# The phase carried from chunk to chunk: a second matmul into the same bank in place of a transfer and two POOL instructions

## The chip, the cores and the metric

The kernel runs on one core of a Trainium2 chip, in one launch. The metric is the device time of one execution in microseconds, the median of several. Engines are named as in the profile: PE is TensorE's matmuls and PEld its weight loads, DVE is VectorE, ACT is ScalarE, POOL is GpSimd, SP is SyncE, which issues the transfers.

## The reference

Gated linear attention with complex decays over 4 x 8 heads, 768 steps and 48 channels, then a mixture of eight experts and a second feed-forward part on the 3072 rows. Only the first concerns the change:

```python
B, H, S, D = q.shape                       # 4, 8, 768, 48
mag = np.sqrt(a_re * a_re + a_im * a_im)
scale = np.minimum(mag, 0.999) / (mag + 1e-06)
a_re_n, a_im_n = (a_re * scale, a_im * scale)
for t in range(S):
    ar, ai = (a_re_n[:, :, t, :, None], a_im_n[:, :, t, :, None])
    new_re = ar * S_re - ai * S_im
    new_im = ar * S_im + ai * S_re
    kv = np.einsum('bhd,bhe->bhde', k[:, :, t], v[:, :, t])
    S_re, S_im = (new_re + kv, new_im)
    y[:, :, t] = np.einsum('bhd,bhde->bhe', q[:, :, t], S_re)
```

## The kernel before

The program has three parts that follow each other at barriers: attention (0 to about 295 us in the profiled execution), routing and experts, and the second feed-forward part (from about 645 us). The change lies in `gated_attention`.

**Tiles.** The 768 steps are cut into 6 chunks of 128. A tile is one chunk of one batch, 128 steps on the partitions and 8 x 48 = 384 channels, so there are 24 tiles; tile n is chunk n // 4 of batch n % 4. Elementwise work handles two tiles at once, a pair j (tiles 2j and 2j + 1). The chunk before the one of pair j belongs to pair j - 2.

**What is computed.** The product of the decays up to a step is magnitude and phase. The log magnitude of each step (`logr`, L498, VectorE) and its phase (`phi`, an arctangent, L303, ScalarE) are summed over the chunk's steps by a matmul with a triangular matrix each: `causal` for the magnitude (L610, into bank `psL`) and `causal_turn`, which also divides by 2 pi, for the phase (L606, into bank `psT`). These two matmuls are `gates(n)`. ScalarE rounds the turns (`turn`, L253), VectorE takes the rounded from the sum (`frac`, L445; it holds the negative of the fraction), ScalarE makes sine and cosine of it (L311, L315), and VectorE multiplies q and k with them (`parts`, L455). TensorE turns these (L538, L544), multiplies them to scores (L554), which VectorE masks (`mask`, L370), then makes the outputs from the state and the masked scores (L571, L575); VectorE copies them (`copy_y`, L392), TensorE turns them back (L584), VectorE copies x out (`copy_x`, L400, L401), ScalarE squares it (L260).

**The carried phase.** Magnitude starts anew in every chunk, since the state takes the decay; phase does not, so the phase at the end of the chunk before must be added. SP sends row 127 of `frac` to a one-partition tile `carry` (L198), POOL multiplies it with minus 2 pi (L359) and adds it to row 0 of `phi` (L363), each on 1 x 768 elements. The triangular sum then holds it in every step. This is done for pairs 2 to 11, ten times.

**Order.** Each engine has its own hand-written instruction order, tied by semaphores. There are 15 rounds (`it` 0 to 14). In round `it` the front work (gates' inputs) is for pair it, the middle work (turns, decays, parts) for pair it - 1, the back work (scores, outputs) for pair it - 2. Here a round is counted from its first ScalarE instruction L276 to the next round's. TensorE has two slots a round. Each turns q and k, makes the state update L594, the other half of the scores of the tile before, the turn back, then one gate, then the outputs of the tile before and half of the scores. The gate of the first slot, called the first gate here, is for tile 2 it - 1; that of the second slot, the second gate, is for tile 2 it. TensorE's wait for the masks comes just ahead of scores L554 and of outputs L571/L575. POOL has, per round, the state updates L344, the tangent L354, and the two instructions of the carry behind them.

Of the kernel before, what the change touches and what calls it, by code (L numbers as in the profile page):

```python
# [11 lines left out]
ACT = mybir.ActivationFunctionType  # L12
# [3 lines left out]
P = 128  # L16
# [16 lines left out]
def gated_attention(nc, q, k, v, a_re, a_im, emb, tau, x_rows, ident, router, flag, xo, x_out, load_weights):  # L33
# [35 lines left out]
    with ExitStack() as ctx:  # L69
# [20 lines left out]
        turn, frac = sb("turn", pair), sb("frac", pair)  # L90
        carry = sb("carry", [1, 2, 2 * DM])
# [22 lines left out]
        s_carry, s_dec = ([sem(f"{n}_loaded{i}") for i in range(2)] for n in ("carry", "decay"))  # L114
# [5 lines left out]
        phi_done, scaled, carried = sem("phase_done"), sem("carry_scaled"), sem("carry_added")  # L120
# [38 lines left out]
        def _(sp):  # L159
# [29 lines left out]
            for it in range(ROUNDS):  # L189
# [4 lines left out]
                if m is not None and m + 2 < NP:  # L194
                    sp.wait_ge(f_done, 2 * m + 2)
                    if m >= 2:
                        sp.wait_ge(carried, m - 1)
                    sp.dma_start(carry[:, m % 2], frac[P - 1:P].rearrange("p u c -> p (u c)")  # L198
                                 ).then_inc(s_carry[m % 2], 16)
# [30 lines left out]
        def _(act):  # L230
# [37 lines left out]
            for it in range(ROUNDS):  # L268
# [37 lines left out]
                if m is not None:  # L306
                    act.wait_ge(f_done, 2 * m + 2)
                    act.activation(turn[:], frac[:], ACT.Abs).then_inc(abs_done, 1)
                    if m >= 1:
                        act.wait_ge(k_done, 2 * m)  # L310
                    act.activation(wave[:, :, :, 1].rearrange("p u h d -> p (u h) d"),  # L311
                                   frac[:].rearrange("p u (h d) -> p (u h) d", h=H), ACT.Sin,
                                   scale=-TWO_PI).then_inc(sn_done, 1)
                    act.wait_ge(abs_done, m + 1)
                    act.activation(wave[:, :, :, 0].rearrange("p u h d -> p (u h) d"),  # L315
                                   turn[:].rearrange("p u (h d) -> p (u h) d", h=H), ACT.Sin,
                                   scale=-TWO_PI, bias=half_pi[:]).then_inc(cs_done, 1)
# [9 lines left out]
        def _(pool):  # L327
# [3 lines left out]
            pool.memset(causal_turn[:], 1.0 / TURN).then_inc(scaled, 1)  # L331
            pool.wait_ge(scaled, 1)
# [15 lines left out]
            for it in range(ROUNDS):  # L348
# [8 lines left out]
                if f is not None and f >= 2:  # L357
                    pool.wait_ge(s_carry[f % 2], (f // 2) * 16)
                    pool.tensor_scalar(carry[:, f % 2], carry[:, f % 2], -TURN, None, ALU.mult).then_inc(scaled, 1)  # L359
                    pool.wait_ge(scaled, f)  # L360
                    pool.wait_ge(phi_done, f + 1)
                    row = phi[0:1].rearrange("p u c -> p (u c)")
                    pool.tensor_tensor(row, row, carry[:, f % 2], ALU.add).then_inc(carried, 1)  # L363
# [3 lines left out]
        def _(dve):  # L367
# [70 lines left out]
            def frac_turns(n):  # L438
                dve.wait_ge(n_done, n + 1)
                j = n // 2  # L440
                if j >= 1:
                    dve.wait_ge(sn_done, j)
                    if j - 1 + 2 < NP:
                        dve.wait_ge(s_carry[(j - 1) % 2], ((j - 1) // 2 + 1) * 16)
                dve.scalar_tensor_tensor(frac[:, n % 2], turn[:, n % 2], ROUND, psT, ALU.subtract,  # L445
                                         ALU.subtract).then_inc(f_done, 1)
# [84 lines left out]
        def _(pe):  # L531
# [66 lines left out]
            def gates(n):  # L598
                j, u = n // 2, n % 2
                if j >= 2:  # L600
                    pe.wait_ge(carried, j - 1)
                else:
                    pe.wait_ge(phi_done, j + 1)
                if n > 0:
                    pe.wait_ge(f_done, n)
                pe.matmul(psT, causal_turn[:], phi[:, u], start=True, stop=True).then_inc(th_made, 1)  # L606
# [1124 lines left out]
```

## Time and profile before

| what | us |
|---|---|
| median of 3 timed executions | 973.83 (973.51 to 973.84) |
| the profiled execution, its time | 972.39 |
| its span | 970.70 |
| PE busy in it | 849.3 (88%) |
| DVE busy | 466.8 (48%) |
| ACT busy | 382.3 (39%) |
| POOL busy | 168.6 (17%) |
| of which attention (0 to 295): PE, DVE, ACT, POOL | 234.8, 206.1, 202.1, 91.9 |
| mean granted TensorE clock in attention, experts, last part | 0.93, 0.99 (420 to 645), 0.98 |

### The profile page before, as it was taken

To read this page: it belongs to the slowest core of one execution; us is meant where nothing else is said; L and a number is where in the kernel's file an instruction comes from. 1 tells how busy PE (TensorE), PEld (TensorE's weight loads), DVE (VectorE), ACT (ScalarE), POOL (GpSimd) and SP (SyncE) were. 2 spreads that over 40 slices of the span, in tenths; PEclk is the share of its full clock that TensorE was granted. 3 is DMA by queue.
4 is the path that set the end of the run, shared out by engine and by line. 5 is a ranking of instruction groups with operands and counts; after the bars stand their busy time and mean duration, and the time that the engine had idled before them with its cause. 6 is when DMAs were issued, how large, how long until landed. Compare 5 with 4: busy or idle time off the path is not lost. (4 is left out here: it accounts for less than half of the span.)

```text
span 970.7 us, 15469 instructions
## 1 busy us (share of the span) xinstructions
PE 849.3 (88%) x5233; PEld 749.4 (77%) x5234; DVE 466.8 (48%) x713; ACT 382.3 (39%) x606; POOL 168.6 (17%) x200
## 2 busy tenths in 40 slices
PE   1578989889891399999999999939999999999997
PEld 0367788778781389999999999827888888888886
DVE  4677878777656556265455633325322222222211
ACT  5777677777733044244433412113222221212111
POOL 3223334433300312222222222100000000000000
PEclk9798999998995599999999999979999999999999
DMA  9645556565430163454244411010101010100000
GB/s 180 117 72 122 100 100 120 118 157 139 107 108 18 30 244 96 162 178 142 69 165 143 138 42 41 18 52 30 33 17 49 17 49 16 49 8 25 8 25 33
DMA packets 171874, 80.96 MB, mean 83 GB/s; under 512 B 146292, under 2 KB 164604, under 8 KB 171816
## 3 DMA queue, kind: packets, MB, share of 16 engines
q1 hardware_dynamic: 167848, 68.00, 26.7%
q0 software_dynamic: 3968, 12.19, 3.7%
q8 instruction: 36, 0.59, 0.3%
q14 instruction: 22, 0.18, 0.1%
HBM read 64.38 MB, written 15.77 MB: 83 GB/s over the span
## 5 line engine op out<-in xcount | busy, mean ns | idle before, releaser
L1528 PE MATMUL fbank<-yT,wc 128*128 128x512 f32 x972 | 227.3, 392 | 3.1 <-DVE wc L1613 1.5
L1528 PEld LDWEIGHTS fbank<-yT,wc 128*128 128x128 f32 x972 | 181.0, 188 | 41.3 <-DVE wc L1613 2.5
L1091 PE MATMUL ebank<-w_part,xT 128*128 x558 | 136.2, 398 | 0.4 <-issue 0.4
L1120 PE MATMUL ebank<-w_part,hidT 128*128 x744 | 134.9, 336 | 1.2 <-DVE hidT L1198 1.2
L1120 PEld LDWEIGHTS ebank<-w_part,hidT 128*128 128x128 f32 x744 | 130.5, 188 | 3.8 <-issue 1.5
L1091 PEld LDWEIGHTS ebank<-w_part,xT 128*128 128x128 f32 x558 | 103.3, 190 | 21.6 <-issue 1.0
L1162 ACT ACTIVATE hidT<-ebank 128x512 fp32r<-128x512 f32 x62 | 33.8, 595 | 157.5 <-PE ebank L1105 157.5
L1514 PE MATMUL fbank<-wo,hm 128*128 128x384 f32 x432 | 81.4, 342 | 4.0 <-DVE hm L1593 2.2
L1600 DVE TENSOR_TENSOR top<-fbank,top 128x512 f32<-128x512 f32 x36 | 24.9, 692 | 122.9 <-PE fbank L1528 122.9
L1514 PEld LDWEIGHTS fbank<-wo,hm 128*128 128x128 f32 x432 | 77.4, 191 | 6.9 <-ACT ob L1555 2.7
L554 PE MATMUL bank<-QT,KT 96*128 96x128 f32 x384 | 58.7, 300 | 22.8 <-DVE score L370 21.2
L554 PEld LDWEIGHTS bank<-QT,KT 96*128 96x128 f32 x384 | 50.3, 204 | 29.8 <-issue 20.8
L1555 ACT ACTIVATE ob<-fbank 128x384 f32<-128x384 f32 x24 | 11.8, 491 | 139.3 <-PE fbank L1514 139.3
L1211 DVE TENSOR_SCALAR yb<-ebank,slot_gate 128x384 f32<-128x384 f32 x31 | 19.1, 617 | 87.5 <-PE ebank L1120 87.5
L1562 ACT ACTIVATE top<-fbank 128x512 f32<-128x512 f32 x36 | 21.5, 598 | 94.6 <-PE fbank L1528 94.6
L1182 DVE TENSOR_TENSOR w_part<-wbuf,w_part x14 | 47.0, 3355 | 13.5 <-ACT w_part L1147 13.5
L1603 DVE TENSOR_TENSOR top<-fbank,top 128x512 f32<-128x512 f32 x36 | 24.9, 692 | 47.2 <-PE fbank L1528 47.2
L1198 DVE TENSOR_TENSOR hidT<-ebank,hidT 128x512 fp32r<-128x512 f32 x62 | 40.0, 686 | 9.7 <-ACT hidT L1162 9.7
L1191 DVE TENSOR_SCALAR hid<-ebank 128x512 f32<-128x512 f32 x31 | 21.4, 690 | 48.2 <-PE ebank L1091 48.2
L1147 ACT ACTIVATE w_part<-wbuf x14 | 39.1, 2793 | 0.1
L575 PE MATMUL bank<-score,vt 128*48 128x128 f32 x384 | 36.6, 276 | 2.5 <-DVE score L370 2.5
L606 PE MATMUL bank<-phi,causal_turn 128*128 128x384 f32 x48 | 23.0, 566 | 17.3 <-ACT phi L303 17.3
(211 smaller groups left out, 1261.6 us busy)
## 6 DMA issues: line engine op xcount, KB each, us to landing
wbuf<-in_moe_w_dram SPq DMA_DIRECT2D x16, 1536.0 KB, 8.4
are<-in_a_re_dram SPq DMA_DIRECT2D x24, 192.0 KB, 3.3
aim<-in_a_im_dram SPq DMA_DIRECT2D x24, 192.0 KB, 3.6
qt<-in_q_dram SPq DMA_DIRECT2D x24, 192.0 KB, 3.5
kt<-in_k_dram SPq DMA_DIRECT2D x24, 192.0 KB, 3.5
vt<-in_v_dram SPq DMA_DIRECT2D x24, 192.0 KB, 3.5
x_rows<-xo SPq DMA_DIRECT2D x24, 192.0 KB, 2.4
yt<-y_rows SPq DMA_DIRECT2D x6, 768.0 KB, 4.7
```

The costliest lines, as they stand in the source:

```text
L554: ins = pe.matmul(psS[:, h], KT[:, n % 2, h0 + h], QT[:, n % 2, h0 + h], start=True, stop=True)
L575: ins = pe.matmul(to[side], vt[:, n // 2 % 2, n % 2, h * D:(h + 1) * D], score[:, h], start=c == 0, stop=True)
L1091: ins = pe.matmul(psH[b][:], xT[x_part][:, p, k], w1s[w_part][:, bass.ds(half, 1), k, b * BANK:(b + 1) * BANK].rearrange("p a f -> p (a f) ...
L1120: ins = pe.matmul(psY, hidT[h_part][:, c], w2s[w_part][:, bass.ds(half, 1), c].rearrange("p a d -> p (a d)"), start=n + c == 0, stop=n == ...
L1147: act.activation(half_of(parts[HI], n), half_of(stage, n), ACT.Copy).then_inc(done, 1)
L1162: act.activation(hidT[HI][:, b * CB:(b + 1) * CB], psHT[b], ACT.Copy).then_inc(hT_hi, 1)
L1182: dve.tensor_tensor(half_of(parts[LO], n), half_of(stage, n), half_of(parts[HI], n), ALU.subtract).then_inc(done, 1)
L1198: dve.tensor_tensor(hidT[LO][:, b * CB:(b + 1) * CB], psHT[b], hidT[HI][:, b * CB:(b + 1) * CB], ALU.subtract).then_inc(hT_lo, 1)
L1514: ins = pe.matmul(psO, hm[a][:, p, f, t * P:(t + 1) * P], wo[b][:, f], start=n + f == 0, stop=n == 2 and f == FC - 1)
L1528: ins = pe.matmul(psU[f % 2][j][:], wc[a][:, j, k, f * P:(f + 1) * P], yT[b][:, p, k], start=n + k == 0, stop=n == 2 and k == KD - 1)
L1600: dve.tensor_tensor(top[:, f % 2], psU[f % 2][1][:], top[:, f % 2], ALU.max).then_inc(u_two, 1)
L1603: dve.tensor_tensor(top[:, f % 2], psU[f % 2][2][:], top[:, f % 2], ALU.max).then_inc(u_max, 1)
```

## The change

The last row of the fraction is not moved any more. A matrix `last_row` (128 x 128: minus one in its last row, zero elsewhere), made by POOL at the start, is multiplied with the `frac` of pair j - 2 right behind the triangular matmul, into the same bank `psT` with `start=False`. Since only the last row of the matrix is not zero, every step of the tile gets minus the `frac` of step 127, in turns. For that `frac` gets a second buffer (pairs of even and odd number), the transfer, its semaphore and the two POOL instructions go, the gate waits for `phi` itself, and `frac`'s writer no longer waits for the transfer.

```diff
@@
-        turn, frac = sb("turn", pair), sb("frac", pair)
-        carry = sb("carry", [1, 2, 2 * DM])
+        turn, frac = sb("turn", pair), sb("frac", [P, 2, 2, DM])
+        last_row = sb("last_row", [P, P])
@@ sync
-                if m is not None and m + 2 < NP:
-                    sp.wait_ge(f_done, 2 * m + 2)
-                    if m >= 2:
-                        sp.wait_ge(carried, m - 1)
-                    sp.dma_start(carry[:, m % 2], frac[P - 1:P].rearrange("p u c -> p (u c)")
-                                 ).then_inc(s_carry[m % 2], 16)
@@ scalar
-                    act.activation(turn[:], frac[:], ACT.Abs).then_inc(abs_done, 1)
+                    act.activation(turn[:], frac[:, m % 2], ACT.Abs).then_inc(abs_done, 1)
@@ gpsimd
-            pool.memset(causal_turn[:], 1.0 / TURN).then_inc(scaled, 1)
-            pool.wait_ge(scaled, 1)
+            pool.memset(causal_turn[:], 1.0 / TURN)
+            pool.memset(last_row[:], -1.0).then_inc(filled, 1)
+            pool.wait_ge(filled, 1)
+            pool.affine_select(out=last_row[:], in_=last_row[:], compare_op=ALU.is_ge, fill=0.0, base=1 - P,
+                               pattern=[[0, P]], channel_multiplier=1)
@@
-                if f is not None and f >= 2:
-                    pool.wait_ge(s_carry[f % 2], (f // 2) * 16)
-                    pool.tensor_scalar(carry[:, f % 2], carry[:, f % 2], -TURN, None, ALU.mult).then_inc(scaled, 1)
-                    pool.wait_ge(scaled, f)
-                    pool.wait_ge(phi_done, f + 1)
-                    row = phi[0:1].rearrange("p u c -> p (u c)")
-                    pool.tensor_tensor(row, row, carry[:, f % 2], ALU.add).then_inc(carried, 1)
@@ vector
-                    if j - 1 + 2 < NP:
-                        dve.wait_ge(s_carry[(j - 1) % 2], ((j - 1) // 2 + 1) * 16)
-                dve.scalar_tensor_tensor(frac[:, n % 2], turn[:, n % 2], ROUND, psT, ALU.subtract,
+                dve.scalar_tensor_tensor(frac[:, j % 2, n % 2], turn[:, n % 2], ROUND, psT, ALU.subtract,
@@ tensor
-                if j >= 2:
-                    pe.wait_ge(carried, j - 1)
-                else:
-                    pe.wait_ge(phi_done, j + 1)
+                pe.wait_ge(phi_done, j + 1)
                 if n > 0:
                     pe.wait_ge(f_done, n)
-                pe.matmul(psT, causal_turn[:], phi[:, u], start=True, stop=True).then_inc(th_made, 1)
+                ins = pe.matmul(psT, causal_turn[:], phi[:, u], start=True, stop=j < 2)
+                if j >= 2:
+                    ins = pe.matmul(psT, last_row[:], frac[:, j % 2, u], start=False, stop=True)
+                ins.then_inc(th_made, 1)
```

TensorE, second gate of round 4, between the turned k (L544, after the change L532) and the outputs. `carry_added` is POOL's semaphore, `phase_done` ScalarE's. Before:

```order
L544 MATMUL bank<-ident,Kcs 96x128 [waits k_copied,k_parts_done]
L544 MATMUL bank<-ident,Kcs 96x128 x3
L606 MATMUL bank<-phi,causal_turn 128x384 [waits frac_turns_done,carry_added]
L610 MATMUL bank<-logr,causal 128x384 [waits decay_done,log_gate_done]
L571 MATMUL bank<-QT,state 48x128 [waits v_loaded0,scores_masked,update_read,y_copied]
```

After:

```order
L532 MATMUL bank<-ident,Kcs 96x128 [waits k_copied,k_parts_done]
L532 MATMUL bank<-ident,Kcs 96x128 x3
L591 MATMUL bank<-phi,causal_turn 128x384 [waits frac_turns_done,phase_done]
L593 MATMUL bank<-frac,last_row 128x384
L598 MATMUL bank<-logr,causal 128x384 [waits decay_done,log_gate_done]
L559 MATMUL bank<-QT,state 48x128 [waits v_loaded0,scores_masked,update_read,y_copied]
```

One matmul more stands between the two of the gate; everything behind it keeps its order.

POOL, rounds 4 to 6, with the tangent (L354, then L351) and the state update (L344, then L341). Before:

```order
L354 TENSOR_TENSOR tan<-aim,rinv 128x768 [waits inverse_a_re_done]
L359 TENSOR_SCALAR carry<-carry 1x768 [waits carry_loaded0]
L363 TENSOR_TENSOR phi<-phi,carry 1x768 [waits phase_done,carry_scaled]
L344 TENSOR_TENSOR state<-fresh,decay 96x384 [waits y_made,update_read]
L354 TENSOR_TENSOR tan<-aim,rinv 128x768 [waits inverse_a_re_done]
L344 TENSOR_TENSOR state<-fresh,decay 96x384 [waits y_made,update_read]
L359 TENSOR_SCALAR carry<-carry 1x768 [waits carry_loaded1]
L363 TENSOR_TENSOR phi<-phi,carry 1x768 [waits phase_done,carry_scaled]
```

After:

```order
L351 TENSOR_TENSOR tan<-aim,rinv 128x768 [waits inverse_a_re_done] x4
L341 TENSOR_TENSOR state<-fresh,decay 96x384 [waits y_made,update_read]
L351 TENSOR_TENSOR tan<-aim,rinv 128x768 [waits inverse_a_re_done]
L341 TENSOR_TENSOR state<-fresh,decay 96x384 [waits y_made,update_read] x2
L351 TENSOR_TENSOR tan<-aim,rinv 128x768 [waits inverse_a_re_done]
```

Between one round's update and the next POOL now has the tangent alone.

## Rows read from the trace of the kernel before

**Rows 1.** Starts of five rounds (L276), ScalarE, from the timeline: start us, us, engine, line

```profile
103.39 0.84 ACT L276 ACTIVATE lnr<-are 128x768 f32<-128x768 f32 x1 [0.39 <-DVE are L466]
...
124.88 0.84 ACT L276 ACTIVATE lnr<-are 128x768 f32<-128x768 f32 x1 [0.39 <-DVE are L466]
...
146.66 0.85 ACT L276 ACTIVATE lnr<-are 128x768 f32<-128x768 f32 x1 [0.69 <-DVE are L466]
...
211.42 0.85 ACT L276 ACTIVATE lnr<-are 128x768 f32<-128x768 f32 x1 [0.69 <-DVE are L466]
...
234.76 0.84 ACT L276 ACTIVATE lnr<-are 128x768 f32<-128x768 f32 x1 [1.96 <-DVE are L466]
```

**Rows 2.** VectorE and ScalarE in the second half of round 5, timeline

```profile
117.75 0.96 DVE L455 TENSOR_TENSOR Qcs<-qt,wave 128x768 f32<-128x768 f32 x1 [1.97 <-ACT wave L315]
...
121.23 0.52 ACT L260 ACTIVATE squares<-xo 128x384 bf16<-128x384 f32 x1 [3.52 <-DVE raw_logits L401]
```

**Rows 3.** TensorE, second gate of round 5 and what follows it, timeline

```profile
118.64 0.81 PE L606 MATMUL bank<-phi,causal_turn 128*128 128x384 f32 x2
119.29 0.81 PE L610 MATMUL bank<-logr,causal 128*128 128x384 f32 x2
120.78 0.43 PE L571 MATMUL bank<-QT,state 96*48 96x128 f32 x4 [0.69 <-DVE score L370]
```

**Rows 4.** Copy_y on VectorE at the ends of rounds 6, 10, 11 and in 12, timeline

```profile
145.47 0.69 DVE L392 COPY yT<-bank 112x512 f32<-112x512 f32 x1 [0.21 <-PE bank L575]
...
233.56 0.69 DVE L392 COPY yT<-bank 112x512 f32<-112x512 f32 x1 [1.48 <-PE bank L575]
...
255.35 0.69 DVE L392 COPY yT<-bank 112x512 f32<-112x512 f32 x1 [0.23 <-PE bank L575]
...
263.38 0.69 DVE L392 COPY yT<-bank 112x512 f32<-112x512 f32 x1 [0.84 <-PE bank L575]
```

**Rows 5.** POOL's two groups of lines, then the addition and the gate of round 2

```profile
L359 POOL TENSOR_SCALAR carry<-carry 1x768 f32<-1x768 f32 x10 | 25.1, 2513 | 0.8
...
L363 POOL TENSOR_TENSOR phi<-phi,carry 1x768 f32<-1x768 f32 x10 | 21.2, 2120 | 18.1 <-ACT phi L303 17.8
...
50.24 1.81 POOL L363 TENSOR_TENSOR phi<-phi,carry 1x768 f32<-1x768 f32 x1 [4.11 <-ACT phi L303]
...
52.49 0.81 PE L606 MATMUL bank<-phi,causal_turn 128*128 128x384 f32 x2
```

**Rows 6.** The start of the kernel, POOL and VectorE, timeline

```profile
2.75 0.29 POOL L335 TENSOR_SCALAR_AFFINE_SELECT causal_turn<-causal_turn 128x128 f32<-128x128 f32 x1
...
8.54 0.56 DVE L466 TENSOR_SCALAR are<-are 128x768 f32<-128x768 f32 x1
```

**Rows 7.** The log gate L498 in rounds 4, 6 and 10, and POOL beside it, timeline

```profile
90.10 0.96 DVE L498 SCALAR_TENSOR_TENSOR logr<-lnr,rinv 128x768 f32<-128x768 f32 x1 [0.27 <-ACT rinv L294]
...
132.08 0.83 POOL L344 TENSOR_TENSOR state<-fresh,decay 96x384 f32<-96x384 f32 x1 [3.59 <-PE bank L575]
133.00 2.12 POOL L359 TENSOR_SCALAR carry<-carry 1x768 f32<-1x768 f32 x1
...
133.07 1.56 DVE L498 SCALAR_TENSOR_TENSOR logr<-lnr,rinv 128x768 f32<-128x768 f32 x1 [0.27 <-ACT rinv L294]
...
219.52 0.82 POOL L344 TENSOR_TENSOR state<-fresh,decay 96x384 f32<-96x384 f32 x1 [4.48 <-PE bank L575]
...
219.61 1.55 DVE L498 SCALAR_TENSOR_TENSOR logr<-lnr,rinv 128x768 f32<-128x768 f32 x1 [0.27 <-ACT rinv L294]
```

**Rows 8.** TensorE's wait for mask L370 in rounds 6 and 10, timeline

```profile
137.71 1.15 PE L554 MATMUL bank<-QT,KT 96*128 96x128 f32 x8 [2.50 <-DVE score L370]
...
224.27 2.05 PE L554 MATMUL bank<-QT,KT 96*128 96x128 f32 x8 [1.63 <-DVE score L370]
```

**Rows 9.** Windows of 1 us: us, PE busy, PEclk, DMA share, GB/s

```profile
140.00:141.00 1.00, 1.00 (x7) 0.50 0.17 34
181.00:182.00 1.00, 1.00 (x9) 1.00 0.57 167
```

More of the change, by code:

```diff
@@ L113, in gated_attention @@
         s_a, s_qk, s_v = ([sem(f"{n}_loaded{i}") for i in range(2)] for n in ("a", "qk", "v"))
-        s_carry, s_dec = ([sem(f"{n}_loaded{i}") for i in range(2)] for n in ("carry", "decay"))
+        s_dec = [sem(f"decay_loaded{i}") for i in range(2)]
         ends_out = sem("decay_rows_stored")
@@ L119, in gated_attention @@
         lm_done, ze_done, l_done = sem("log_magnitude_done"), sem("eps_over_magnitude_done"), sem("log_gate_done")
-        phi_done, scaled, carried = sem("phase_done"), sem("carry_scaled"), sem("carry_added")
+        phi_done, filled = sem("phase_done"), sem("consts_filled")
         th_made, l_made = sem("turns_made"), sem("log_decay_made")
@@ L311, in _ @@
                     act.activation(wave[:, :, :, 1].rearrange("p u h d -> p (u h) d"),
-                                   frac[:].rearrange("p u (h d) -> p (u h) d", h=H), ACT.Sin,
+                                   frac[:, m % 2].rearrange("p u (h d) -> p (u h) d", h=H), ACT.Sin,
                                    scale=-TWO_PI).then_inc(sn_done, 1)
```

## The prediction

> **What bounds the kernel now.** I read the chain of waits first: it starts at 645 us and is TensorE's from there to the end, so it says nothing of the attention stage (0 to 295 us), the only one that the change touches. Behind that stage each next one waits for it at a barrier, so a microsecond of the attention stage is taken as one of the kernel.
>
> Inside it I read the starts of the rounds [rows 1]: 103.39, 124.88, 146.66, 211.42 and 234.76, that is 21.49 us for round 5, 21.78 for round 6 and 23.34 for round 10. Four of the seven full rounds 4 to 10 last 21.47 to 21.50, two last 21.78, one 23.34. What holds a common round is read from who waits for whom [rows 2]: VectorE waits 1.97 us for ScalarE's cosine (L315), then ScalarE waits 3.52 us for VectorE (copy_x), and so on round the loop. TensorE stands beside it with slack: in round 5 its second gate runs at 118.64, and it then waits 0.69 us for a mask [rows 3]. The odd rounds are those in which TensorE came late: copy_y (L392) waits for outputs L575 for 0.21 us at 145.47 (a like row stands at 210.23), 1.48 at 233.56, 0.23 at 255.35 and 0.84 at 263.38 [rows 4]. So two questions decide: does the removed work stand on the loop, and what does 13 us more of TensorE do in it.
>
> **The removed work.** POOL loses ten scalings (25.1 us) and ten additions (21.2 us) [rows 5]. The result of the addition is wanted by the second gate. In the tightest round, 2, it is ready at 50.24 + 1.81 = 52.05 and the gate starts at 52.49, behind transposes that follow each other without a gap; in round 5 POOL is done 1.8 us ahead of the gate. No TensorE wait was on it, so the gate starts no earlier: 0. SP loses ten DMA issues and the waits on frac and on the addition; the next SP instruction waits for the decays, which come later in every round, so it goes out as before: 0. Ten small transfers less, and VectorE's wait for them, which never ended last: 0. At the start POOL gets one more memset and one more selection ahead of the constants' semaphore. Their like take at most 0.29 us each (L335 ends at 3.04), so the semaphore comes by about 3.6 us, and VectorE reaches its wait at 8.54 [rows 6]: 0, hidden by prepare_experts.
>
> One removed cost is seen on VectorE. The log gate L498 takes 0.96 us in rounds 0 to 4, 1.23 in round 5 and about 1.55 in rounds 6 to 11, whenever POOL works beside it [rows 7]: in round 6 beside the scaling (133.00) and just behind the state update L344 (132.08). In round 10, though, L498 (219.61) starts 0.09 us behind a state update of 0.82 us, which the change keeps. So some of the 0.6 us stays: the update comes 0.65 us later behind the first gate's added matmul and takes the scaling's place beside L498 in rounds 6, 8 and 9 (I take 0.2 us saved there), and comes too late to hold it in the others (0.6 saved). None of it is on the loop: round 4 with 0.96 and rounds 7 and 8 with 1.55 last the same 21.5 us, since VectorE then waits 1.6 to 2.3 us for the cosine. Its worth is only that the mask which TensorE waits for comes earlier. The Trainium skill (SBUF — State Buffer, Who interferes with whom) says that a VectorE instruction with two SBUF inputs and a GpSimd instruction that reads SBUF exclude each other, the later waiting until the first is through. By that rule L498 would have waited for the whole scaling, to 135.12, and ended past 136; the row ends at 134.63, so the rows agree that one holds the other, and not for how long.
>
> **The added work.** Twenty matmuls of the gate's form, ten in first gates (rounds 3 to 12) and ten in second gates (rounds 2 to 11). The price of one is the distance from the gate to the next matmul: 119.29 - 118.64 = 0.65 us [rows 3], 20 x 0.65 = 13.0 us of TensorE; at half the clock it would be twice that, 1.3 us. Adding into the bank rather than overwriting it costs nothing more that can be seen: the pairs L571 and L575 do so now at the pace of the others. The bounds are 0, were it all hidden, and 1.3; I take 0.65, the row at full clock.
> In a first gate the delay is swallowed by the next wait for mask L370. That idle is 1.62, 2.50, 1.63, 2.49, 2.50, 1.63 and 1.63 us in rounds 5 to 11 (rows of two in [rows 8]). In a second gate of a common round the wait of 0.69 us takes it, and 0.9 us more lies between the end of outputs and copy_y. Exposed is the first gate of round 12, where no front work is left and VectorE waits 0.84 us for outputs already [rows 4]: **+0.65**.
>
> **The clock.** TensorE's granted clock falls to half (the lower of its two levels) behind some of those idles, for about 3 us, in round 10 for 6.5: 0.50 at 140 us, after the idle of 2.50, but 1.00 at 181 after one of 2.49 [rows 9]; and it did fall after 1.63 in rounds 10 and 11, not after 1.62 and 1.63 in 5 and 7. Each of the four falls from round 6 on made outputs late: 0.29 us in rounds 6 and 9 (21.78 less 21.49), 1.85 in round 10, 0.23 at the end of round 11.
> The idles shrink: by 0.65 us at the front and, at the end, by what L498 saves. 1.63 becomes about 0.4, and I take it that no fall follows so short a wait: -1.85 - 0.23 = **-2.08**. 2.50 becomes about 1.65, as long as those of which two in four were followed by a fall. The three (rounds 6, 8 and 9) had two falls, 0.58 us; I take one, which costs 0.29 + 0.65 for the second gate's matmul, now exposed, less 0.2 for the earlier mask, 0.74: **+0.16**. The short idles of rounds 7, 10 and 11 owed their shortness to a late round before them; where that goes they are of 1.65 too, three of them, with one fall: **+0.74**.
> Sum: 0.65 - 2.08 + 0.16 + 0.74 = -0.53 us. The profiled execution took 972.39 us (span 970.70), which becomes 971.86; the median of the timed runs is 973.83, 1.44 above it, and becomes **973.3**.
>
> **The rivals.** First, **no fall is left** from round 6 on, since TensorE rests less: -0.58 - 2.08 + 0.65 = -2.0, 971.8 us; falls in rounds 3 and 4 cost nothing visible, and can give no more. For it speaks that each idle shortens, against it that 1.63 was enough twice. The Trainium skill (TensorE: Matmul & The Clock Gate, Part 1) says that the low clock is the default and activity releases it, which would speak for this side; the rows agree in that each fall stands behind an idle.
> Second, **the falls stay** and the added matmul is exposed in each. The place is the second gate of a round with a fall: slack there is gone (copy_y waits already), so all of the 0.65 us counts. Four falls give 2.6 us, with round 12 3.25: 977.1 us. It decides as soon as three of the four come back, or new ones in their place. For it: 1.65 us lies within the lengths that had falls; against: rounds 10 and 11.
> Third, **VectorE is the bound** and the 0.6 us count in full: seven rounds, -4.2, 969.6 us. The equal rounds speak against it.
> Fourth, **the change moves no time**: the loop is ScalarE's and VectorE's, and only round 12 is paid: +0.65 with as many falls as before but harmless: 974.5.
>
> **How the numbers follow.** Forecast 0.50, no fall left 0.16, falls stay 0.17, VectorE the bound 0.03, no time moved 0.14. I count as a difference what exceeds 0.2%, 1.95 us, about what a measurement of this kernel can tell: below 971.9 or above 975.8. The first rival lies on the lower line and the forecast's tail reaches past both, so faster 0.16, same 0.65, slower 0.19. The range reaches to the first rival with 0.5 us to spare for the late stages, whose own clock shifts with the start, and two thirds of the way to the second: 971.2 to 976.2.
>
> **What would show it.** In the changed profile: ten pairs each of added matmuls 0.65 us apart; the second gate starting as far behind its transposes as before; L498 back to 0.96 us in some of rounds 5 to 11; the idle before L554 at most about 1.7 us; common rounds still of 21.5 us; TensorE's low clock behind fewer of them, and copy_y waiting only there; round 12 longer by 0.65. It would be wrong if common rounds change their length, if added matmuls take over 1 us at full clock, or if the falls come in other places than behind the mask's idle.

## The result, and the profile after

| | median us | range | executions |
|---|---|---|---|
| before | 973.67 | 972.84 to 974.40 | 8 |
| changed | 970.73 | 969.89 to 972.12 | 8 |

The ratio is 0.9974, with an interval of 0.9964 to 0.9984: the changed kernel is faster by 0.26%, or 2.5 us. The two medians stand 2.9 us (0.30%) apart; the ratio is not that of the medians, and differences in microseconds below are those of medians. The forecast was 973.3 us, no difference that can be told, with a range down to 971.2; the time lies 0.5 us below that range. A repetition, reported further down, gave 971.52 and 0.9978. The profiled execution of the changed kernel took 972.05 us, at the slow end of its timed ones, and that of before 972.39, below all eight of its own. So the two traces differ by 0.34 us where the medians differ by 2.9. That gap is the main thing to explain.

The page of the changed kernel: its first lines (busy time of each engine) and POOL and the clock in 40 slices.

```profile
span 970.3 us, 15503 instructions
...
PE 860.7 (89%) x5273; PEld 754.4 (78%) x5274; DVE 463.7 (48%) x713; ACT 382.4 (39%) x606; POOL 123.4 (13%) x182
...
POOL 3100112211100302222222222100000000000000
PEclk9698999999996599999999999969999999999999
```

PE has 11.4 us more than before and POOL 45.2 us less, as the change says. The matmuls are also to be seen one by one. Second gate of round 5 and the outputs behind it, changed kernel, timeline (start us, us, engine, line; answers to [rows 3]):

```profile
118.70 0.81 PE L591 MATMUL bank<-phi,causal_turn 128*128 128x384 f32 x2
119.34 0.81 PE L593 MATMUL bank<-frac,last_row 128*128 128x384 f32 x2
119.99 0.81 PE L598 MATMUL bank<-logr,causal 128*128 128x384 f32 x2
...
121.11 0.43 PE L559 MATMUL bank<-QT,state 96*48 96x128 f32 x4 [0.31 <-DVE score L360]
```

The three stand 0.64 and 0.65 us apart, and the wait for the mask shrank from 0.69 to 0.31. Counted from the round's start, the outputs begin 17.40 us in (121.11 - 103.71) against 17.39 before: the second gate's matmul is hidden.

Starts of rounds on ScalarE, changed kernel, timeline (as [rows 1]; those of rounds 8 and 9, at 168.88 and 190.36, left out):

```profile
103.71 0.85 ACT L270 ACTIVATE lnr<-are 128x768 f32<-128x768 f32 x1 [0.74 <-DVE are L454]
...
125.20 0.84 ACT L270 ACTIVATE lnr<-are 128x768 f32<-128x768 f32 x1 [0.39 <-DVE are L454]
147.40 0.84 ACT L270 ACTIVATE lnr<-are 128x768 f32<-128x768 f32 x1 [1.11 <-DVE are L454]
...
212.55 0.84 ACT L270 ACTIVATE lnr<-are 128x768 f32<-128x768 f32 x1 [1.09 <-DVE are L454]
234.03 0.84 ACT L270 ACTIVATE lnr<-are 128x768 f32<-128x768 f32 x1 [0.39 <-DVE are L454]
```

Rounds 5, 7, 8 and 10 last 21.48 or 21.49 us, the common length of before. Rounds 6 and 9 last 22.20 and 22.19: they carry all that is late from round 5 on. Copy_y on VectorE tells by whom (as [rows 4]):

```profile
146.21 0.69 DVE L382 COPY yT<-bank 112x512 f32<-112x512 f32 x1 [0.63 <-PE bank L563]
...
211.35 0.69 DVE L382 COPY yT<-bank 112x512 f32<-112x512 f32 x1 [0.61 <-PE bank L563]
...
254.32 0.68 DVE L382 COPY yT<-bank 112x512 f32<-112x512 f32 x1
...
262.51 0.69 DVE L382 COPY yT<-bank 112x512 f32<-112x512 f32 x1 [1.48 <-PE bank L563]
```

In round 12 (262.51) the wait is 1.48 where it was 0.84: the exposed first gate, +0.64. At the end of round 11 it waits for nothing any more. The TensorE idle ahead of the second scores (as [rows 8]), in rounds 6, 8 and 10:

```profile
137.78 1.13 PE L542 MATMUL bank<-QT,KT 96*128 96x128 f32 x8 [1.60 <-DVE score L360]
...
181.46 1.13 PE L542 MATMUL bank<-QT,KT 96*128 96x128 f32 x8 [1.60 <-DVE score L360]
...
224.82 1.13 PE L542 MATMUL bank<-QT,KT 96*128 96x128 f32 x8 [0.40 <-DVE score L360]
```

And the granted clock behind them, in windows (us, PE busy, PEld, DVE, ACT, POOL, PEclk, DMA share, GB/s; as [rows 9]):

```profile
0.00:295.00 295.00, 243.97 (x2126) 206.95 (x2127) 203.25 (x348) 202.83 (x344) 46.58 (x58) 0.94 0.55 119
...
141.00:142.00 1.00, 1.00 (x5) 0.82 (x4) 1.00 (x3) 0.00 (x0) 0.00 (x0) 0.50 0.00 0
...
205.00:206.00 1.00, 1.00 (x7) 0.97 (x6) 1.00 (x2) 0.00 (x0) 0.00 (x0) 0.50 0.51 102
...
225.00:226.00 1.00, 1.00 (x11) 1.00 (x10) 0.00 (x0) 1.00 (x3) 0.00 (x0) 1.00 0.64 205
```

An idle of 2.50 has become 1.60 and one of 1.63 has become 0.40. The clock is at half behind the ones of rounds 6 and 9, and full behind those of 8 and 10 (it was also full from 181 to 182). Last, the log gate beside POOL in round 6 and alone in round 10 (as [rows 7]):

```profile
133.05 0.83 POOL L341 TENSOR_TENSOR state<-fresh,decay 96x384 f32<-96x384 f32 x1 [4.24 <-PE bank L563]
133.39 1.30 DVE L486 SCALAR_TENSOR_TENSOR logr<-lnr,rinv 128x768 f32<-128x768 f32 x1 [0.27 <-ACT rinv L288]
...
220.74 0.96 DVE L486 SCALAR_TENSOR_TENSOR logr<-lnr,rinv 128x768 f32<-128x768 f32 x1 [0.27 <-ACT rinv L288]
```

In round 6 the gate takes 0.34 us more than in round 10, beside the state update alone, as no other POOL work is left there.

**The early fall.** One thing lies ahead of the rounds that the forecast compares. In the trace before, the clock is also at half from 56 to 60 us, around the start of round 3. The scores L554 and the state update L594 come late, and three VectorE instructions wait for them. Before, first of the three:

```profile
60.10 0.69 DVE L370 TENSOR_TENSOR score<-bank,causal 128x512 f32<-128x512 f32 x1 [0.57 <-PE bank L554]
```

The window from 58 to 59 us (columns as above), before and then in the second trace of the changed kernel:

```profile
58.00:59.00 1.00, 1.00 (x6) 1.00 (x5) 1.00 (x3) 0.00 (x0) 0.00 (x0) 0.50 0.00 0
```

```profile
58.00:59.00 1.00, 1.00 (x11) 1.00 (x11) 1.00 (x3) 0.00 (x0) 0.00 (x0) 1.00 0.00 0
```

This fall is in both traces of the kernel before (round 3 lasts 22.36 and 22.24 us) and in neither of the changed kernel; where nothing else is late, as in the second of these, round 3 lasts 21.49. So it costs about 0.8 us. In the first trace of the changed kernel another one took its place: the clock is at half from 71 to 78 us, and round 3 lasts 22.23.

**The ledger of the two traces.** Attention ends with a table load of ScalarE at 296.95 us before and 296.08 after, 0.87 us earlier:

| term | us |
|---|---|
| start of round 3 (59.56, now 59.66) | +0.10 |
| round 3 (22.36, now 22.23) and round 4 (21.47, now 21.82) | +0.22 |
| rounds 6 and 9 (21.78, now 22.20 and 22.19) | +0.83 |
| round 10 (23.34, now 21.48) | -1.86 |
| the other full rounds | -0.02 |
| start of round 11 to the table load (62.19, now 62.05) | -0.14 |

The last line holds +0.64 for round 12, so the fall of round 11 that went was worth 0.78. Behind the attention stage the changed kernel's trace is 0.53 us longer (972.05 - 296.08 against 972.39 - 296.95), where nothing was changed. In the fourteen traces of this study that part lasts 674.6 to 676.0 us, so a single pair of traces can't settle differences of 1 us.

### The profile page after: what moved, and what is told of

Its sections match the earlier page's. It is cut to its first block and busy times, and to the rows that moved or that the text cites. A ratio compares the mean times of both kernels' runs of the same rounds, so it can differ in the third digit from the quotient of the medians.

```text
span 970.3 us, 15503 instructions
## 1 busy us (share of the span) xinstructions
PE 860.7 (89%) x5273; PEld 754.4 (78%) x5274; DVE 463.7 (48%) x713; ACT 382.4 (39%) x606; POOL 123.4 (13%) x182
## 5 line engine op out<-in xcount | busy, mean ns | idle before, releaser
L542 PE MATMUL bank<-QT,KT 96*128 96x128 f32 x384 | 56.2, 291 | 14.3 <-DVE score L360 13.1
L542 PEld LDWEIGHTS bank<-QT,KT 96*128 96x128 f32 x384 | 48.0, 196 | 21.0 <-ACT QT L230 12.1
```

The lines of the kernel that those rows point to most:

```text
L542: ins = pe.matmul(psS[:, h], KT[:, n % 2, h0 + h], QT[:, n % 2, h0 + h], start=True, stop=True)
```

## Experiments

All ratios are to the kernel before, run on the same chip at the same time (medians 973.47, 973.20 and 973.82 in the three such groups). "Clock" is TensorE's mean granted clock of an execution; before it is 0.944 on average in 33 executions.

### The two halves of the change apart

The first kernel has the removal only, so it leaves out the carried phase altogether:

```diff
-                ins = pe.matmul(psT, causal_turn[:], phi[:, u], start=True, stop=j < 2)
-                if j >= 2:
-                    ins = pe.matmul(psT, last_row[:], frac[:, j % 2, u], start=False, stop=True)
+                ins = pe.matmul(psT, causal_turn[:], phi[:, u], start=True, stop=True)
```

> The changed kernel without the second matmul (so the carried phase is left out of the computation): the removals alone. Theory 1, TensorE's idle and its clock: the saving is made by TensorE resting 0.65 us less ahead of the mask wait. Without the matmuls the idles are about 2.3 us again, the low clock follows in rounds 3, 4 and most of 6, 8, 9, and the time is 972.5 to 973.7, above the changed kernel's 970.7. Theory 2, VectorE and POOL: the saving is what the removed POOL work took from VectorE (L498 1.55 to 0.96 us) or from the gate. Then the time is 970.1 (970.7 less the 0.65 us of round 12) or lower. Theory 3, the two programs differ only in how the late stages fall against the clock: 970 to 974 with no pattern.

Measured: 971.71 us (969.54 to 974.26, 12 executions), ratio 0.9981 (0.9968 to 0.9994). That lies between the first two forecasts. In its trace the log gate takes 0.96 us in rounds 8 and 9, and the idles there are 1.91 and 1.90 instead of 2.49 and 2.50. In rounds 6 and 7 it still takes 1.54 and 1.55, with a state update of POOL started 0.1 us ahead of it. The trace is of an execution of 972.82, above the median, and its attention stage is no shorter than before (297.71), so it does not show where the 1.8 us come from.

The second is the kernel before, with transfer and POOL's work, and a matmul with a matrix of zeros in the same twenty places:

```diff
-                pe.matmul(psT, causal_turn[:], phi[:, u], start=True, stop=True).then_inc(th_made, 1)
+                ins = pe.matmul(psT, causal_turn[:], phi[:, u], start=True, stop=j < 2)
+                if j >= 2:
+                    ins = pe.matmul(psT, nothing[:], phi[:, u], start=False, stop=True)
+                ins.then_inc(th_made, 1)
```

> The kernel before, with a matmul of a zero matrix added into the same bank at the same twenty gates: the added TensorE work alone, with the transfer and POOL's work still there. Theory 1: L498 stays at about 1.5 us so the idles are 1.9 us at most, falls in rounds 10 and 11 go; 971 to 972. Theory 2: slower than before by 0.65 us or more, 974.3. Theory 3: no pattern.

Measured: 972.76 us (971.60 to 973.94, 12), ratio 0.9995 (0.9985 to 1.0004), clock 0.951. That is between the first two forecasts as well.

So 13 us more of TensorE cost nothing, and if anything give 0.7 us back (the interval holds 1). The removal by itself gives 1.8 us. Together that is 2.5, near the 2.9 and 2.3 measured for the whole change. How many of the clock's falls each half takes away is not shown by one trace of each.

### POOL's work put back where nobody waits for it

If the removal is worth 1.8 us, which part of it? The next three are the changed kernel with POOL's two instructions back in every round, on a spare tile that nothing reads. No transfer comes back, and no other engine waits for this work; POOL itself still waits for `phi`:

```diff
+                if f is not None and f >= 2:
+                    pool.tensor_scalar(spare[:, 0], spare[:, 0], -TURN, None, ALU.mult).then_inc(scaled, 1)
+                    pool.wait_ge(scaled, 2 * f - 2)
+                    pool.wait_ge(phi_done, f + 1)
+                    pool.tensor_tensor(spare[:, 1], spare[:, 1], spare[:, 0], ALU.add).then_inc(scaled, 1)
+                    pool.wait_ge(scaled, 2 * f - 1)
```

They differ in where the spare tile is cleared. First, among the constants:

> The changed kernel with POOL's scaling and addition put back on spare memory, waited for by nobody. Theory 1: as the changed kernel, 970.7 to 971.5 (the mask comes up to 0.3 us later where L486 is held, so idles are a little longer). Theory 2: the saving is gone, 973 to 974.

Measured: 973.21 us (971.91 to 974.27, 11), ratio 0.9995 (0.9987 to 1.0004). That is as theory 2 had it. Round 0 began 0.5 us late here. That was not the constants: POOL had made them by 4.7 us, and VectorE came late out of a wait for the small transfer of `tau`, of 0.67 us where it is 0.17 before. Why the transfer came late is not shown.

Second, behind POOL's numbering work:

> The changed kernel with POOL's scaling and addition on spare memory again, now with the spare memory cleared behind the start's numbering and not ahead of the constants (in the run before, round 0 began 0.5 us later). Theory 1a: POOL's work costs through the log gate: L498 takes 1.5 us in place of 1.3 and the update's wait, so the mask comes 0.2 to 0.6 us later and outputs with it in rounds with a fall (copy_y waits 0.85 us in place of 0.63), and the idles ahead of the mask are longer: 972 to 973. Theory 1b: it was the late start and chance: 970.7 to 971.3.

Measured: 973.86 us (972.56 to 975.26, 11), ratio 1.0006 (0.9997 to 1.0015), above both forecasts. This was not clean either. POOL and VectorE at the start of this kernel, timeline:

```profile
8.46 1.37 POOL L336 MEMSET spare<- 1x1536 f32 x1 [0.15 <-POOL io_gp L700]
8.59 1.65 DVE L463 TENSOR_SCALAR are<-are 128x768 f32<-128x768 f32 x1
```

The clamp of VectorE takes 0.56 us otherwise [rows 6]; beside the clearing it took 1.65, ending 0.4 us behind it, and round 0 began 1.1 us late. So a third kernel clears the tile in round 1:

> The changed kernel with POOL's scaling and addition on spare memory at the old place, the spare memory now cleared by POOL in round 1, where nothing waits for it (the clearing had held VectorE at the start of the two runs before, by 0.5 and 1.1 us). Theory A, the removed POOL work saved time by holding the log gate and so the mask, which makes each fall of the clock dearer (copy_y waits 0.85 us in place of 0.63) and the idle 0.6 us longer behind a fall: 972.3 to 973. Theory B, the clearing at the start made those runs slow: 970.7 to 971.2.

Measured: 973.78 us (971.86 to 974.47, 12), ratio 0.9998 (0.9988 to 1.0008), above both forecasts, with round 0 on time. The changed kernel beside it on the same chip: 971.52. **POOL's two instructions, for which no engine waits, cost 2.3 us**, the whole of the saving. It is not that POOL comes late with its other work: in rounds 3 to 10 it still waits 4.4 us or more for TensorE ahead of each state update, and 1.15 us or more for ScalarE ahead of each tangent. Its mean clock is 0.951, no lower than that of the changed kernel (0.950, timed beside it); so the price is not more low clock in all. In the trace, the log gate and POOL in round 6, then the scores' idle:

```profile
134.43 1.51 DVE L496 SCALAR_TENSOR_TENSOR logr<-lnr,rinv 128x768 f32<-128x768 f32 x1 [0.27 <-ACT rinv L289]
135.21 2.71 POOL L359 TENSOR_SCALAR spare<-spare 1x768 f32<-1x768 f32 x1
138.01 1.97 POOL L362 TENSOR_TENSOR spare<-spare 1x768 f32<-1x768 f32 x1
...
139.05 1.13 PE L552 MATMUL bank<-QT,KT 96*128 96x128 f32 x8 [1.63 <-DVE score L370]
```

Here the scaling starts 0.78 us behind the log gate; what the gate meets first is the state update at 134.30 us. In rounds 5, 8 and 10 the gate is free (0.96 us), and the scaling holds the second product behind it, k times the inverse decay, which takes 1.57 us instead of 0.94. Round 5:

```profile
114.63 2.72 POOL L359 TENSOR_SCALAR spare<-spare 1x768 f32<-1x768 f32 x1
115.29 1.57 DVE L506 TENSOR_TENSOR kt<-kt,Rinv 128x768 f32<-128x768 f32 x1
```

The mask stands behind that product, and the idle is 1.03 or 1.04 us in these rounds; in rounds of the changed kernel with a free gate it is 0.40. Copy_y of the same kernel at the ends of rounds 7, 9 and 11 and in round 12:

```profile
168.90 0.69 DVE L392 COPY yT<-bank 112x512 f32<-112x512 f32 x1 [0.78 <-PE bank L573]
...
212.86 0.69 DVE L392 COPY yT<-bank 112x512 f32<-112x512 f32 x1 [0.84 <-PE bank L573]
...
256.84 0.69 DVE L392 COPY yT<-bank 112x512 f32<-112x512 f32 x1 [0.86 <-PE bank L573]
265.52 0.69 DVE L392 COPY yT<-bank 112x512 f32<-112x512 f32 x1 [1.48 <-PE bank L573]
```

With POOL's work a fall makes copy_y wait 0.78 to 0.86 us where the changed kernel has 0.61 and 0.63, so a round with one lasts 22.38 to 22.42 instead of 22.20; rounds 5, 8 and 10 last 21.52 and 21.53 instead of 21.48, as the addition there ends just behind the start of the cosine product (0.99 or 1.00 us instead of 0.96). Round 6, with a product of 0.96, lasts 21.49. Those are pieces of 0.2 and 0.04 us. The rest lies in where the falls come: round 4 lasts 23.36 us here, and round 11 has a fall that costs 1.4 us, in this trace, in both earlier variants and in the second kernel above (all four have POOL's work beside added matmuls; their table load comes 63.44 to 63.49 us behind the start of round 11), and in neither trace of the changed kernel (62.05 and 62.06). Why it falls there with POOL's work and not without is not shown by more than these six traces: the idle ahead of it is 1.63 in the one and 1.60 in the other, and the changed kernel with filler (below) has a fall there too.

### Does the clock carry it? More work for TensorE

The changed kernel with a further matmul by zero in each gate, 13 us more again:

```diff
-                    ins = pe.matmul(psT, last_row[:], frac[:, j % 2, u], start=False, stop=True)
+                    ins = pe.matmul(psT, last_row[:], frac[:, j % 2, u], start=False, stop=False)
+                    ins = pe.matmul(psT, nothing[:], phi[:, u], start=False, stop=True)
```

> The changed kernel with a further matmul of zeros in each of the twenty gates, so 0.65 us more of TensorE each. Theory 1: idles ahead of the mask fall to about 1.0 us in all rounds, the clock stays up from round 5 on; +0.65 in round 12 and about +0.65 where rounds 3 and 4 still fall, less 0.7 in rounds 6 and 9 each: 970 to 971. Theory 2: slower than the changed kernel by 0.65 to 2 us (971.4 to 972.7), since TensorE's slack of 1.6 us at the second gate is then used up.

Measured: 971.28 us (970.18 to 973.74, 10), ratio 0.9980 (0.9971 to 0.9990), clock 0.957, 0.3 us above the first forecast. In the trace no fall is left from round 5 on: rounds 5 to 10 last 21.47 to 21.49, and the log gate takes 0.96 us in all of them. One fall was dear, in round 4 (24.01 us). Its idle and copy_y behind it, timeline:

```profile
93.15 2.05 PE L544 MATMUL bank<-QT,KT 96*128 96x128 f32 x8 [1.78 <-DVE score L362]
...
103.73 0.69 DVE L384 COPY yT<-bank 112x512 f32<-112x512 f32 x1 [1.48 <-PE bank L565]
```

The clock there, windows of 1 us (columns as above; the clock is 0.50 in all those left out):

```profile
94.00:95.00 1.00, 1.00 (x7) 1.00 (x7) 0.00 (x0) 1.00 (x2) 0.00 (x0) 0.50 0.88 180
...
99.00:100.00 1.00, 1.00 (x3) 0.57 (x2) 1.00 (x2) 1.00 (x4) 0.00 (x0) 0.64 0.08 16
```

Twice the added work costs no time beyond a few tenths. The next two put the work in another place. They put filler right ahead of the idle: the first matmul of the state update is made several times over, in the second slot of each round from 3 on, which overwrites the same bank with the same values.

```diff
-                for h in range(H):
+                for h in ([0] * 5 if n % 2 and n >= 3 else []) + list(range(H)):
```

On the changed kernel, five more (0.83 us a round):

> The changed kernel with the first matmul of the state update made five times more (0.83 us) in the second slots of rounds 3 to 11, into the same bank and overwritten, where TensorE waits for the mask anyway. Theory 1: TensorE's clock stays up from round 5 on, all those rounds last 21.48 us and nothing is added to the second gate or to round 12: 969 to 970, below the changed kernel. If idle time had no part in it, the time stays at 970.7 or goes up.

Measured: **969.42 us** (968.64 to 969.59, 5), ratio 0.9960 (0.9946 to 0.9973), as theory 1 had it. On the kernel before, eight more (1.3 us a round), transfer and POOL's work untouched:

> The kernel before with eight such matmuls (1.3 us) at the same place, with the transfer and POOL's work untouched. Theory 1: the falls of the clock are what the kernel before loses, so with its idles cut to 1.2 us and less it comes to 970 to 971, as fast as the changed kernel, with nothing removed. Theory 2 (the removed work itself): 973.5 or slower.

Measured: 970.15 us (969.18 to 971.11, 6), ratio 0.9970 (0.9958 to 0.9982), again as theory 1 had it. **The kernel before with filler alone is as fast as the changed kernel.** Its attention stage ends at 294.31 us, 2.6 before that of the kernel without filler. Its idles, timeline, rounds 6 and 11, and copy_y at the ends of rounds 10 and 11 and in 12:

```profile
137.70 1.13 PE L554 MATMUL bank<-QT,KT 96*128 96x128 f32 x8 [1.14 <-DVE score L370]
...
245.75 1.13 PE L554 MATMUL bank<-QT,KT 96*128 96x128 f32 x8 [0.27 <-DVE score L370]
```

```profile
231.71 0.69 DVE L392 COPY yT<-bank 112x512 f32<-112x512 f32 x1 [0.19 <-PE bank L575]
...
253.21 0.68 DVE L392 COPY yT<-bank 112x512 f32<-112x512 f32 x1
260.75 0.69 DVE L392 COPY yT<-bank 112x512 f32<-112x512 f32 x1 [0.84 <-PE bank L575]
```

Idles of 2.50 are 1.14 there, rounds 4 to 10 last 21.48 to 21.80, and this trace has no dear fall like that of 1.85 us. The filled changed kernel has idles of 0.75 from round 6 on and all rounds from 5 to 10 at 21.47 or 21.48. One fall is left to it there, in round 11, behind an idle of 0.75, and it costs 1.2 us (63.21 us from the start of the round to the table load, for 62.05). Timeline:

```profile
244.22 1.76 PE L542 MATMUL bank<-QT,KT 96*128 96x128 f32 x8 [0.75 <-DVE score L360]
```

### The same kernel profiled again

> The kernel before once more, for a second profile: the timed executions stand at 973.5 and the profiled one at 972.4, so the first profile should show fewer falls of the clock, or cheaper ones, than this one: attention ending 0.5 to 2 us later than 296.95 and one or two falls more.

Measured: 972.57 us. Attention ended at 297.27 us, 0.32 behind the first trace, where 0.5 to 2 was forecast, with one fall more. Copy_y at the end of round 7 in this second trace of the kernel before:

```profile
168.80 0.69 DVE L392 COPY yT<-bank 112x512 f32<-112x512 f32 x1 [1.71 <-PE bank L575]
```

The dear round is now round 7 (23.47 us), which lasted 21.50 in the first trace; round 10, then 23.34, lasts 21.81. From round 6 on there are five falls where the first trace had four. The Trainium skill (TensorE: Matmul & The Clock Gate, Part 1) says of the matmuls at a kernel's start that the number at the low clock varies between runs of one and the same kernel; the two traces show the same in the middle of a kernel, with the dear fall in round 10 in one and in round 7 in the other.

The changed kernel again, in the third group:

> The changed kernel once more, for a second profile. Its profiled execution took 972.05, the median of the timed ones 970.73. In an execution near the median there should be one fall of the clock with a late copy_y fewer, or a cheaper one, in rounds 3 to 11, and the attention stage should end 0.6 to 1.3 us before the first profile's 296.08.

Measured: 971.52 us (970.48 to 972.32, 8), ratio 0.9978 (0.9966 to 0.9991). Its trace, of 971.16 us, has the falls of rounds 4, 6 and 9 as before, but none in round 3 (21.49 instead of 22.23 us); attention ends at 295.26, 0.82 us before the first, as forecast. Against the second trace of the kernel before that is 2.0 us.

### POOL's work moved behind the log gate

If POOL's work costs time because it holds the log gate (as it does in rounds 6, 8 and 9 of the kernel before), moving it behind the gate should give that back. Once in the changed kernel with the spare work, once in the kernel before:

```diff
+                    pool.wait_ge(l_done, f + 1)
                     pool.tensor_scalar(spare[:, 0], spare[:, 0], -TURN, None, ALU.mult).then_inc(scaled, 1)
```

```diff
+                    pool.wait_ge(l_done, f + 1)
                     pool.tensor_scalar(carry[:, f % 2], carry[:, f % 2], -TURN, None, ALU.mult).then_inc(scaled, 1)
```

> The same spare POOL work, but started only when VectorE's log gate is done, so the scaling cannot hold it. Theory A: most of the cost of the run beside it goes: 970.7 to 971.5, with the log gate at 1.3 or 0.96 us as in the changed kernel. Theory C, POOL's work costs in another way, such as holding VectorE's products of q and k: as the run beside it, 972.3 to 973.

Measured: 981.34 us (976.45 to 981.74, 6), ratio 1.0063 (1.0040 to 1.0086).

> The kernel before with one wait more: POOL scales the carried row behind the log gate. Theory A: the log gate is still held by the state update in some rounds, but comes 0.3 to 0.6 us earlier in rounds 6, 8 and 9, whose idles fall from 2.5 to 1.9 or 2.2 us: 0.3 to 1 us less than before, 972.5 to 973.2. Theory C: no change, 973.3 to 973.8.

Measured: 979.36 us (976.82 to 980.39, 6), ratio 1.0058 (1.0040 to 1.0077).

Both missed by far, and the trace says why. VectorE, POOL and the second gate in round 6 of the second of them (the kernel before with the later scaling), timeline:

```profile
137.28 4.23 POOL L360 TENSOR_SCALAR carry<-carry 1x768 f32<-1x768 f32 x1 [1.22 <-DVE logr L499]
137.71 0.95 DVE L508 TENSOR_TENSOR qt<-qt,R 128x768 f32<-128x768 f32 x1
138.58 0.95 DVE L509 TENSOR_TENSOR kt<-kt,Rinv 128x768 f32<-128x768 f32 x1
...
141.60 1.81 POOL L364 TENSOR_TENSOR phi<-phi,carry 1x768 f32<-1x768 f32 x1
142.40 1.83 DVE L456 TENSOR_TENSOR Qcs<-qt,wave 128x768 f32<-128x768 f32 x1 [2.27 <-ACT wave L315]
...
143.46 0.91 PE L607 MATMUL bank<-phi,causal_turn 128*128 128x384 f32 x2 [0.30 <-POOL phi L364]
```

The log gate is no longer held (0.96 us here in most rounds). But the scaling now stands beside two products of VectorE and takes 4.23 us instead of 2.12. So the addition comes late, beside the first product with the cosine, L456, the very instruction behind the loop's longest wait [rows 2]. It takes 1.83 us instead of 0.96, and the round lasts 22.37: 21.49 + 0.87 = 22.36. In the other kernel rounds with a product of 2.37 us last 22.89 (21.48 + 1.41), and rounds 6 and 9, in which the addition ended at most 0.2 us behind the product's start, 21.51 and 21.52. **What POOL's work costs is decided by the VectorE instruction that it meets**: up to 0.6 us at the log gate or the product behind it, which TensorE's idle takes up, 0.9 to 1.4 us at the cosine product, which the round pays in full. By which falls of the clock the first kind then comes to 2.3 us is shown only for the pieces above.

## Why the prediction was right or wrong

**The start, SP, the transfer, the order:** right. Round 0 starts in time, the second gate stands as far behind its transposes as before, and a round without a fall has kept its 21.48 us.

**The added work:** right. 0.65 us each, hidden in the mask's waits, and +0.64 in round 12 for a forecast of +0.65. The second experiment bears out the sum: twenty matmuls more make the kernel no slower.

**The log gate and the idles:** right in size. The gate takes 1.30 us in rounds 6, 8 and 9 (0.25 saved, forecast 0.2), and 0.96 in rounds 5, 7 and 10 (forecast 0.6 saved); only round 11 has 1.30 where 0.96 was forecast. 2.50 became 1.60 (forecast 1.65), 1.63 became 0.40 (0.4).

**The worth of the removed work:** here the prediction failed. It put POOL's removal at 0 ("Its worth is only that the mask which TensorE waits for comes earlier") and let it in only as shorter idles and as 0.2 us off a fall's price. The removal alone gives 1.8 us, and putting POOL's work back alone takes 2.3 us. The route was named, its price was not: with POOL's work the mask comes later, the idle ahead of it grows, and each fall is dearer by 0.2 us. That falls come at worse places is seen in these traces, and why is open. That the common rounds of before do not depend on the gate's length was read rightly; but the loss is in the others.

**The clock term:** right in kind, wrong in how it was sized. The three parts of it against the two traces: falls of rounds 10 and 11 gone, forecast -1.85 and -0.23, measured -1.86 and -0.78 (the forecast of the second took copy_y's wait of 0.23 for its whole cost, but the low clock went on into round 12). One fall left of the idles of 2.50, forecast +0.16; there were two, in rounds 6 and 9, together +0.83. One new fall in rounds 7, 10 or 11, forecast +0.74: none came. The +0.35 of round 4 is not a new fall, as the clock was at half from 94 to 98 us before too; there it had cost nothing, now copy_y waits 0.26 us for it. With -0.13 in round 3 (one fall there for another), +0.10 ahead of it and +0.64 in round 12 the attention stage of the pair changed by -0.9 us for a forecast of -0.5. That the changed kernel's trace (972.05) comes within 0.2 us of the 971.86 forecast for it is chance: the terms miss by more and cancel, and the stages behind took 0.5 us longer.

**A fall put at nothing.** That "falls in rounds 3 and 4 cost nothing visible, and can give no more" did not hold. Only rounds 4 to 10 had been compared; round 3 lasted 22.36 us, and the fall at its start cost 0.8 of them. Both traces of the changed kernel are without it. In the second the 0.8 us are gone (21.49); in the first another fall takes 0.7 of them back (22.23).

**The range** was not what its words say: two thirds of the way from 973.3 to 977.1 is 975.8, not 976.2, and 971.8 less 0.5 is 971.3. The result lies below either.

**From the profiled execution to the median:** this step failed with it. The prediction carried the 1.44 us by which the median of before exceeds its trace over to the changed kernel. But which idles have falls changes from execution to execution, and the trace of before was a mild one: its mean clock was 0.947, the average of that kernel's executions 0.944. The trace of the changed kernel was a poor one: 0.947, where its eight executions average 0.952. So the changed kernel's median lies 1.3 us below its trace, not 1.44 above it. The second traces of both, 972.57 and 971.16 us, are 1.4 us apart, again less than the medians, though not timed side by side. How the falls lie in the executions that were only timed is not recorded, and stays open.

**The rivals.** "No fall is left" gave 971.8, the nearest time (VectorE as the bound, 969.6, is 0.1 us farther off), but not by its mechanism: two falls stayed from round 6 on. It is the kernels with filler that come near its condition. "The falls stay" (977.1) fell: a fall with the matmul exposed costs 0.7 us, but they were fewer. "VectorE is the bound" fell with the equal rounds, and "no time moved" with the result.

## What to carry to other kernels

Price an instruction that nobody waits for by the VectorE instruction that runs beside it, and that one by who waits for it: here two POOL instructions of one partition cost 2.3 us with no wait on them, and moved beside a product of the loop they made the kernel before 5.5 us slower. Where TensorE's clock falls behind an idle, the falls of one trace are a sample: take several executions and their mean clock before sizing the term. And try filler in such an idle before taking work away; a one-line edit on the kernel before gave as much (970.15) as the whole change, and on the changed kernel 969.42, the fastest of this study (the intervals of its ratio and of the changed kernel's overlap, and the two were not timed side by side).

## What was not expected of the hardware

- A POOL instruction on one partition holds VectorE's products on all 128. The addition of 1 x 768 elements (1.81 us, ending at 143.41) held the product, which started at 142.40 and takes 0.96 us alone, until 144.23. The Trainium skill (SBUF — State Buffer, Who interferes with whom) has the later of two such instructions wait until the first is through, which would be 143.41 + 0.96 = 144.37: the trace agrees within 0.14 us. For the scaling it does not: of 2.12 us in [rows 7] it held the log gate for 0.6 only, and was itself stretched to 4.23 us beside two products of 0.95 that started behind it.
- A memset on POOL, which reads nothing, held a VectorE instruction with one input: 1.65 us instead of 0.56.
- Falls of the clock follow idles of 1.60 us in rounds 6 and 9 and not in 8 and 11, in both traces of the changed kernel, while in the kernel before they changed rounds between two executions. The filled changed kernel has one behind an idle of 0.75, and the kernel before has none in round 8 behind 2.49.
- TensorE's work is not what limits this stage: 13 us more changed the time by -0.7 us (interval of the ratio 0.9985 to 1.0004), and 26 us more than before (and no POOL work) went with a kernel 2.2 us faster (0.9980).
